# Three of the second batch's seven low halves move from VectorE to GpSimd

## The edit

GpSimd makes the second, fourth and sixth low halves of the second batch's operands, behind its sums of weights for pair 6 and ahead of those for pair 7; VectorE makes the other four, at the places that they had. Who waits for a low half now counts on two semaphores.

```diff
@@ -442,13 +442,17 @@
         return None
 
 
+
     X_LO_POOL = 5
 
     def wait_x_lo(engine, b, n=PRODUCTS - 1):
-        if b == 0:
+        if b > 0:
+            engine.wait_ge(s_x_lo, X_LO_POOL + (n + 1) // 2)
+            engine.wait_ge(s_x_lo_dve, PRODUCTS - X_LO_POOL + n // 2 + 1)
+        else:
             engine.wait_ge(s_x_lo, min(n + 1, X_LO_POOL))
-        if b > 0 or n >= X_LO_POOL:
-            engine.wait_ge(s_x_lo_dve, PRODUCTS * b + n + 1 - X_LO_POOL)
+            if n >= X_LO_POOL:
+                engine.wait_ge(s_x_lo_dve, n + 1 - X_LO_POOL)
 
     def bank_of(at):
         return EVEN_BANK if at % 2 == 0 else ODD_BANK
@@ -1435,9 +1439,9 @@
                     sum_tokens(2 * (fp - SUM_PAIR) + SUMS_AT.index(at))
                 for i, piece in PUMP["product", pr, at]:
                     split_item_lo(i, piece)
-                if b + 1 < B and fp == SPLIT_PAIR and at >= 9:
+                if b + 1 < B and fp == SPLIT_PAIR and at in (9, 11, 13):
                     split_x_lo(b + 1, at - 9)
-                if b > 0 and fp == 0 and at < 2:
+                if b > 0 and fp == 0 and at == 1:
                     split_x_lo(b, 5 + at)
                 if b > 0 and fp == 0 and at in MOVE_Y_AT:
                     move_y(b - 1, MOVE_Y_AT[at])
@@ -1641,6 +1645,10 @@
             pool.wait_ge(s_x_hi, n + 1)
             pool.tensor_tensor(x_ops[:, n, 1], A_OPS[n], x_ops[:, n, 0].bitcast(f32), ALU.subtract).then_inc(s_x_lo)
 
+        def split_second_x_lo(n):
+            pool.wait_ge(s_x_hi, PRODUCTS + n + 1)
+            pool.tensor_tensor(x_ops[:, n, 1], A_OPS[n], x_ops[:, n, 0].bitcast(f32), ALU.subtract).then_inc(s_x_lo)
+
         def sum_tokens():
             a11, a21 = xr[:, 0:KH, 0:HALF], xr[:, 0:KH, HALF:S]
             a12, a22 = xr[:, KH:KD, 0:HALF], xr[:, KH:KD, HALF:S]
@@ -1713,6 +1721,9 @@
                 scale_tokens(1)
             for side in range(2):
                 sum_weights(pr, side)
+            if pr == FPAIRS:
+                for n in (1, 3, 5):
+                    split_second_x_lo(n)
 
 
         pool.wait_ge(s_route_act, 2)
```

## The computation

```python
def reference(q, k, v, proj, ...):
    x = attention(q, k, v, proj)             # 2 batches x 8 heads, 768 x 64, masked by hash bucket
    x = x.transpose(0, 2, 1, 3).reshape(1536, 512)
    xn = x / rms(x) * rms_g                  # first layer: 512 -> 1536 -> 512
    g, val = xn @ w_gate, xn @ w_val
    x = (g * sigmoid(g) * val) @ w_out
    return routed_experts(x)                 # second layer: 8 experts, 512 -> 1024 -> 512, some tokens skipped
```

## Baseline

| what | value |
| --- | --- |
| time, median of 3 runs | 708.02 us (707.84 to 708.8) |
| the profiled execution's own time | 706.39 us |
| its span | 704.6 us |
| granted TensorE clock, mean | 0.993 of full speed |
| busy: PE / DVE / ACT / POOL | 681.2 / 572.5 / 456.8 / 276.0 us |
| busy from 412 to 424 us: PE / DVE / ACT / POOL | 11.14 / 10.94 / 5.91 / 3.83 of 12.00 us |
| busy from 424 to 436 us: PE / DVE / ACT / POOL | 11.49 / 11.92 / 7.71 / 3.02 of 12.00 us |

### One profiled run, no edit

The page is one execution under the profiler, slowest core; times in us unless marked ns, Lnnn a source line. Parts: engine busy times, 40 slices in busy tenths (PEclk is TensorE's granted clock), DMA queues, the critical chain, the costliest instruction groups (busy, mean ns, idle before and its releaser), DMA issues.

```text
span 704.6 us, 12501 instructions
## 1 busy us (share of the span) xinstructions
PE 681.2 (97%) x4089; PEld 621.9 (88%) x4089; DVE 572.5 (81%) x1070; ACT 456.8 (65%) x926; POOL 276.0 (39%) x484
## 2 busy tenths in 40 slices
PE   5999999999999998899999999999999999999997
PEld 4899999999999987799999988999999988788886
DVE  2999999999899998897677799757677776699994
ACT  3888888889888879764454455524434444478881
POOL 4745555554745586582424242222232001113211
PEclk9999999999999999899999999999999999999999
DMA  5031312214020000222221212621122437789991
GB/s 158 24 91 25 112 48 66 91 54 150 25 91 24 24 24 1 67 83 91 83 67 33 89 61 70 229 91 58 33 90 90 137 118 268 289 284 394 383 333 37
DMA packets 43876, 78.99 MB, mean 112 GB/s; under 512 B 3993, under 2 KB 22433, under 8 KB 43808
## 3 DMA queue, kind: packets, MB, share of 16 engines
q1 hardware_dynamic: 41680, 74.26, 31.5%
q0 software_dynamic: 1280, 3.65, 1.4%
q10 hardware_dynamic: 848, 0.22, 0.1%
HBM read 63.99 MB, written 8.39 MB: 103 GB/s over the span
## 4 chain that ended last, share of the span: by engine, by line
PE 56%; DVE 4%; ACT 2%; issue 2%; POOL 0%; POOLq 0%; DVEq 0%; ACTq 0%
PE psum L757 23%; PE psum L778 13%; PE psum L902 6%; PE psum L942 6%; PE psum L798 1%; DVE w_split L1300 1%; PE psum L919 1%; PE psum L843 1%; PE psum L789 1%; DVE x_ops L1276 1%; ACT x_ops L1014 1%; ACT exps L993 1%; PE psum L663 0%; PE psum L879 0%; PE psum L677 0%
## 5 line engine op out<-in xcount | busy, mean ns | idle before, releaser
L757 PE MATMUL psum<-x_ops,w_split 128*128 128x384 f32 x1008 | 189.8, 341 | 5.0 <-ACT tokens L1089 1.9
L757 PEld LDWEIGHTS psum<-x_ops,w_split 128*128 128x128 f32 x1008 | 178.7, 190 | 12.1 <-DVE tokens L1391 3.2
L1300 DVE TENSOR_TENSOR w_split<-weight_raw,w_split 128x512 fp32r<-128x512 f32 (+1 forms) x158 | 138.3, 910 | 0.9 <-ACT w_split L1027 0.9
L1027 ACT CAST w_split<-weight_raw 128x512 fp32r<-128x512 f32 (+1 forms) x158 | 107.7, 725 | 17.4 <-PE psum L778 17.2
L986 ACT CAST et_hi<-psum 128x384 fp32r<-128x384 f32 x192 | 87.7, 492 | 30.1 <-PE psum L663 29.7
L1250 DVE CUSTOM_DVE_ANT_0 masked<-psum,penalty 128x768 f32<-128x768 f32 x96 | 91.3, 951 | 15.1 <-DVE penalty L1241 8.3
L1259 DVE TENSOR_TENSOR et_lo<-psum,et_hi 128x384 fp32r<-128x384 f32 x192 | 97.2, 547 | 5.2 <-ACT et_hi L986 4.8
L993 ACT ACTIVATE exps<-masked,row_bias 128x768 f32<-128x768 f32 x96 | 91.7, 956 | 6.4 <-DVE row_bias L1250 6.3
L663 PE MATMUL psum<-ident,exps 128*128 128x128 f32 x576 | 92.2, 274 | 2.4 <-DVE et_lo L1259 2.0
L778 PE MATMUL psum<-w_split,act_hi 128*128 128x512 f32 x288 | 90.9, 397 | 0.0
L1630 POOL TENSOR_TENSOR weight_raw<-weight_raw 128x256 f32<-128x256 f32 x24 | 19.6, 815 | 154.5 <-DVE w_split L1300 84.1
(11 more groups left out here) (182 smaller groups left out, 1255.1 us busy)
## 6 DMA issues: line engine op xcount, KB each, us to landing
weight_raw<-in_moe_w_dram SPq DMA_DIRECT2D x46, 512.0 KB, 5.9
q_lh<-q_hl SPq DMA_DIRECT2D x32, 192.0 KB, 2.9
weight_raw<-in_moe_w_gate_dram SPq DMA_DIRECT2D x12, 512.0 KB, 3.7
weight_raw<-in_moe_w_val_dram SPq DMA_DIRECT2D x12, 512.0 KB, 3.5
weight_raw<-in_moe_w_out_dram SPq DMA_DIRECT2D x12, 512.0 KB, 3.6
xs<-in_moe_w_dram SPq DMA_DIRECT2D x9, 512.0 KB, 6.2
raw_more<-in_moe_w_dram SPq DMA_DIRECT2D x9, 512.0 KB, 5.6
v_raw<-in_v_dram SPq DMA_DIRECT2D x8, 384.0 KB, 5.0
```

Source lines behind the costliest of these rows:

```text
L757: m = pe.matmul(psum[:, bank_of(at), 0:HALF], weight(i + of_sums, part)[:, w], x_ops[:, n, x_part, kk], start=(n in (0, 1, 4) and kk == 0 ...
L1027: act.copy(weight(i, 0)[:, cols], raw_of(i)[:, cols]).then_inc(s_hi)
L1300: dve.tensor_tensor(weight(i, 1)[:, cols], raw_of(i)[:, cols], weight(i, 0)[:, cols].bitcast(f32), ALU.subtract).then_inc(s_lo)
```

## On the chip

The kernel needs nearly the same time, 0.43% more.

| kernel | median | runs | ratio to before, 95% interval |
| --- | --- | --- | --- |
| before | 707.84 us (707.08 to 708.8) | 9 | |
| after | 710.96 us (709.11 to 712.81) | 9 | 1.0043 (1.003 to 1.0056) |

The change made the kernel 0.43% slower, 3.1 us. The profiled execution of after took 712.81 us, the slowest of the nine, with a span of 711.1 us and a mean granted clock of 0.982; the other eight show 0.986 to 0.990. So its span is not compared as a whole; the stretch in which the change acts is.

A forecast was written before the change was run, and what follows sets the result against it. TensorE was taken to set the pace, waiting for VectorE where the change acts. Freed waits of 0.9 + 0.5 = 1.4 us, mostly taken back by the late sums, left a 0.3 to 0.7 us gain: 707.5 us, range 706.5 to 708.3.

The forecast's parts named there:

- VectorE's queue sets TensorE's pace there: From 410 to 436 us TensorE waits for VectorE's additions behind low halves; without anything coming back the gain is 1.4 us.
- the first wait: TensorE's wait for a VectorE addition, put at the second last product of pair 5, 0.9 us.
- GpSimd has time for them: GpSimd can take three low halves of about 0.95 us on VectorE, at 1.83 us each; the products reading them come later.
- The first low half out of VectorE's queue frees nearly the whole first wait: At pair 5, one low half less on VectorE removes nearly all of 0.9 us; the other two would end the second.
- The sums of pair 7 run late: GpSimd's sums move from 417.18 us to about 429 to 433 us, lengthening two VectorE operations by 0.3 + 0.4 us.
- the stop before the seventh product: In pair 6, 0.33 us of idle weight loads before; said to grow and take back most of the 1.4 us.
- The way to the slow side: Late sums hold ScalarE's high halves of pair 7, delaying its SiLU past about 3 us of slack: about 708.8 us; slower 0.07.
- the second wait: TensorE's wait early in pair 6 for a VectorE addition, 0.5 us, ended by moving the other two low halves.

## Afterwards

### Why the prediction was wrong

**The main cause.** The change made the kernel 3.1 us slower, where a gain of 0.3 to 0.7 us was forecast. Two of the three low halves that GpSimd took over, the second and the fourth, ran beside VectorE operations that also read two operands from SBUF, and each held one of those up until it was done itself. The low half of the hidden layer took 2.12 us instead of 0.62, the piece of weights 2.30 instead of 1.23: 2.57 us lost to save one operation of 0.94 us ahead of the addition for which TensorE waited. TensorE's wait there, before the last product of pair 5, grew from 0.86 to 2.30 us, and its granted clock was 0.50 from 426 to 429 us behind it. With these two low halves alone on GpSimd the kernel kept that wait of 2.30 us and took 709.14 us (1.0031 of the time before, 95% interval 1.0013 to 1.0049); with each GpSimd operation cut into four, the same two VectorE operations took 0.86 and 1.08 us, the wait and the fall of the clock were gone, and the kernel took 707.6 us (1.0005, interval 0.9988 to 1.0022).

Point by point, where "the stretch" is the time from ScalarE's first high half of the second batch to its move of product 7 of pair 6, 23.00 us before and 26.70 us after, in one profile of each kernel:

- *VectorE's queue sets TensorE's pace there, and three operations less would be worth about 1.4 us.* Right, but for the place of the first wait, which is before the last product of pair 5 and not the second last. With the three low halves made by nobody, the stretch was 1.22 us shorter and the median 706.13 us against 707.92 (0.9984, interval 0.9971 to 0.9997).
- *GpSimd has time for them, at 1.83 us each, and the products that read them come later.* Right as far as it goes: GpSimd took 1.81 to 1.85 us for each, and TensorE waited for none of them. But idle time on GpSimd was taken to be free.
- *The first low half out of VectorE's queue frees nearly the whole first wait.* This is the step that failed: the wait did not go but grew from 0.86 to 2.30 us. The prediction knew that VectorE's operations on SBUF lengthen beside GpSimd's sums, and charged that price for the sums that move. It charged nothing for the moved low halves themselves, which are the same kind of operation and, at 1.85 us against 0.74 for a sum, hold VectorE longer. The row that showed it was in the profile before: beside the sums, a piece of weights took 1.23 us at 420.41 us, and 0.69 us at 432.09 us with no GpSimd operation near. Even the 0.9 us wait that the change was to cure came from the sums: with only the sixth low half on GpSimd, the sums were gone from that place and so was the wait, with VectorE still making the second and fourth.
- *The sums of pair 7 run late, meet VectorE's seventh low half and a piece of weights, and make the stop before the seventh product grow.* The mechanism was right; the size was put at 0.7 us of lengthening, and it was 1.60 us: 0.53 us on each of the low half (1.49 us, against 0.96) and the piece of weights (1.22, against 0.69), and 0.54 us on a low half of the hidden layer that was left out of the forecast (1.09, against 0.55). The stop, before 0.33 us of the weight loads alone, became 1.27 us of the matmuls. With only the sixth low half on GpSimd, which is what makes the sums late, the stretch was 0.71 us longer than before; the median, 708.1 us, is not apart from before (1.0014, interval 0.9995 to 1.0032), so the late sums are the smaller part.
- *The way to the slow side: the late sums delay ScalarE's SiLU.* The time went to the slow side, but not by this. ScalarE did wait 1.61 us for the sums, and the SiLU behind it then waited on for VectorE's addition, not the other way round.
- *The clock* had no part in the prediction. Where TensorE had waited 2.30 us, the granted clock fell to 0.50 (1.2 GHz), and the matmuls behind it took 1.48 us longer; it fell so too with only the second and fourth on GpSimd. With only the sixth there, with the three left out and with the three in quarters, where the longest waits were 1.17, 0.38 and 0.97 us, it stayed at 1.00 through the stretch.

The sum of the stretch closes when it is counted by the starts of TensorE's products. The first wait is 1.44 us longer (2.30 in place of 0.86). The matmuls behind it, up to the second product of pair 6, took 1.48 us longer, most of them at half the clock. The next three products, the second to the fourth, took 0.79 us less (3.12 in place of 3.91), since the second wait of before, 0.49 us, is gone. The fifth to the seventh, with the stop before the seventh, took 1.56 us more (4.99 in place of 3.43). That is 1.44 + 1.48 - 0.79 + 1.56 = 3.69 us; 3.70 us were measured.

The losses of the two low halves (1.88 us) and of the sixth (0.71 us) add to 2.59 us, not 3.70, because each of these two kernels also saves what the change cannot save, or not twice: with the sixth alone the products with the first wait took 0.91 us less than before, and in both kernels those with the second wait took 0.76 us less. Against that, the three products with the stop before the seventh took 2.39 us more than before with the sixth alone, and 1.56 us more in the change.

Behind the stretch the one profile of the change loses more, with a lower clock from 580 to 620 us (0.91 against 0.96); the median loss of 3.1 us doesn't ask for it, and it is left open.

What the measurements show of the two engines, the Trainium skill states as a rule: "SBUF — State Buffer", section "Who interferes with whom", says that a VectorE instruction with two SBUF inputs contends with a GpSimd instruction that reads SBUF. The same page's "Summary: rules for kernel authors" says that of such a pair the second to issue is blocked until the first finishes. The traces agree, in both directions: VectorE's operations ended 0.42 and 0.55 us after the GpSimd operation that had begun before them, and GpSimd's took 2.93 us instead of 1.83 when VectorE had been first. One turn of the traces goes beyond the rule: in that last case two further VectorE operations with two SBUF operands, begun 0.06 and 0.53 us after GpSimd's, were not held; by its end, GpSimd got in only when VectorE came to an addition from PSUM.

The skill's "Perfetto Trace Analysis", section "Optimizing Scalar/DVE Operations", warns that moving work between these two engines might not help. The runs agree: here it cost 3.1 us in whole operations, and when each was cut into four the time could not be told from before, a gain neither way.

### What to carry to other kernels

Before work moves from a full engine to an idle one, look at what the full engine runs while the idle one works: moving an operation of 0.95 us, which takes 1.83 us on GpSimd, cost VectorE 1.50 and 1.07 us on the operations beside it, which like it read two operands from SBUF. If it has to be there, cut it into pieces: with four pieces in place of one, the VectorE operations beside them lost at most 0.41 us each, and the time came back to that of before, though not to the gain that VectorE's shorter queue was worth. Putting it beside additions from PSUM, which kept their 0.54 us, would be another way; it was not tried here. A VectorE operation that is longer than others of its own line is the sign to look for in the profile before: a piece of weights of 1.23 us among others of 0.69 us was the larger part of the wait that the change set out to remove.

### What was not expected of the hardware

- In these traces the hold went by operation and by who was first: 768 columns in one GpSimd operation made a VectorE operation of 0.55 us last 2.12 us, and the same columns in four made it 0.86 us. The four took 3.81 us together beside VectorE's operations, against 1.85 us for the one that held VectorE off.
- VectorE, once ahead, kept GpSimd waiting over three operations in a row that read two operands from SBUF, each at its usual 0.55 or 0.68 us, and let it in at an addition from PSUM.
- A wait of 2.30 us on TensorE was followed by a granted clock of 0.50 (1.2 GHz) for about three microseconds, in both kernels that had it; so the wait cost the stretch more than its own length.
